# Negation of the first nine units moved to VectorE, and three blocks of a ahead of the output's part in one late slot

## The diff under test

For units 0 to 8 (NEG0 = 9) neg is made by VectorE, right after its comparison of row 0; from unit 9 on by GpSimd as before. In slot NU + 1 = 73, the slot of the last V product, TensorE does blocks 0, 1 and 2 of a of chunk 68 ahead of the output's part of chunk 66, where they came behind it.

```diff
@@ constants
     WARM = 11
+
+    NEG0 = 9
@@ tensor engine, slots
                 probs_v(s - 2)
                 qk(s + 1)
+                columns_of(n, 0, (0, 1, 2, 3)[:4 - len(late_blocks(n))])
                 if s == NU + 1:
                     output(n - 2)
-                columns_of(n, 0, (0, 1, 2, 3)[:4 - len(late_blocks(n))])
                 wait(pe, xraw_done, min(s - 1, NU))
                 turn_hidden(n - 1)
@@ gpsimd
             def negate(u):
-                if not unit(u):
+                if not unit(u) or u < NEG0:
                     return
@@ vector
+            def negate(u):
+                if u >= NEG0:
+                    return
+                dve.wait_ge(kth_ready, 2 * u + 2)
+                wait(dve, e_ready, 2 * (u - 2) + 2)
+                V.tensor_scalar(neg[:, u % 2, :, :], best[:, u % 2, :, 0:TOPK:TOPK - 1], -SCALE, None, ALU.mult
+                                ).then_inc(neg_ready, 1)
@@ vector, slots
                 find(s, 3)
                 below(s, 0)
+                negate(s)
             invert(NU - 1)
```

## The computation

```python
# q, k, v: (4, 8, 576, 64); top_k = 32; d_model 512, d_ff 1536
scores = scale * np.matmul(q, k.transpose(0, 1, 3, 2))
kth = np.partition(scores, -top_k, axis=-1)[..., -top_k:-top_k + 1]
scores = np.where(scores >= kth, scores, -1000000000.0)
scores = scores - np.max(scores, axis=-1, keepdims=True)
attn = np.exp(scores)
attn = attn / (np.sum(attn, axis=-1, keepdims=True) + 1e-09)
x = np.matmul(attn, v).astype(np.float32)
x = np.ascontiguousarray(x.transpose(0, 2, 1, 3)).reshape(B * S, H * D)
a = x @ w_a
b = x @ w_b
out = (a * b @ w_out).astype(np.float32)
```

## Where the time went without the edit

| | |
|---|---|
| median of 3 runs | 807.97 us (807.71 to 808.32) |
| the profiled execution | 808.93 us, its span 806.8 us |
| PE busy | 769.0 us (95%) |
| DVE busy | 739.9 us (92%) |
| ACT busy | 663.5 us (82%) |
| POOL busy | 505.5 us (63%) |
| DMA | 119.17 MB, mean 148 GB/s |

### Profiler output for the unedited kernel

The page is one execution under the profiler, slowest core; times in us unless marked ns, Lnnn a source line. Parts: engine busy times, 40 slices in busy tenths (PEclk is TensorE's granted clock), DMA queues, the critical chain, the costliest instruction groups (busy, mean ns, idle before and its releaser), DMA issues.

```text
span 806.8 us, 18458 instructions
## 1 busy us (share of the span) xinstructions
PE 769.0 (95%) x5963; PEld 689.6 (85%) x5963; DVE 739.9 (92%) x1594; ACT 663.5 (82%) x1626; POOL 505.5 (63%) x560
## 2 busy tenths in 40 slices
PE   5457999999999999999999999999999999999998
PEld 4346888999989898988888889989998888888987
DVE  8999999999999999999999999999999999999500
ACT  6888988888788888888888888888788888888822
POOL 4999876666565566666656566666655565655532
PEclk7558999999999999999999999999999999999999
DMA  7765854434644344445644443453464434443562
GB/s 186 182 173 163 286 187 144 133 107 139 179 143 139 125 137 141 138 148 146 180 137 136 122 139 113 139 140 109 152 171 125 138 126 138 125 135 118 170 216 85
DMA packets 117246, 119.17 MB, mean 148 GB/s; under 512 B 61856, under 2 KB 80288, under 8 KB 117152
## 3 DMA queue, kind: packets, MB, share of 16 engines
q1 hardware_dynamic: 116880, 117.93, 48.4%
q10 hardware_dynamic: 272, 0.07, 0.0%
HBM read 108.53 MB, written 9.44 MB: 146 GB/s over the span
## 4 chain that ended last, share of the span: by engine, by line
PE 91%; ACT 3%; POOL 2%; issue 2%; DMA 1%; SPq 1%; POOLq 0%; ACTq 0%
PE ps L595 39%; PE ps L627 19%; PE ps L564 10%; PE ps L546 9%; PE ps L530 9%; PE ps L606 3%; DMA stage<-in_w 1%; PE ps L496 1%; PE ps L507 1%; POOL w_lo L869 1%; POOL scores L914 1%; ACT w_hi L669 1%; ACT scores L713 0%; ACT scores L753 0%; ACT keep L729 0%
## 5 line engine op out<-in xcount | busy, mean ns | idle before, releaser
L990 DVE MAX8 best<-work 128x8 f32<-128x576 f32 x432 | 304.4, 747 | 0.0
L914 POOL TENSOR_TENSOR scores<-scores,keep 128x576 f32<-128x576 f32 x144 | 205.7, 1431 | 38.9 <-ACT keep L729 38.5
L1007 DVE MATCH_REPLACE8 work<-best,work 128x576 f32<-128x576 f32 x288 | 212.0, 745 | 0.0
L595 PE MATMUL ps<-w_hi,x_hi 128*128 128x384 f32 x576 | 203.3, 353 | 1.1 <-issue 1.1
L595 PE MATMUL ps<-w_hi,x_lo 128*128 128x384 f32 x576 | 195.4, 339 | 0.0
L921 POOL TENSOR_TENSOR ab<-ab 128x384 f32<-128x384 f32 x72 | 73.3, 1019 | 165.5 <-ACT ab L787 165.5
L595 PE MATMUL ps<-w_lo,x_hi 128*128 128x384 f32 x432 | 146.6, 339 | 0.0
L761 ACT COPY probs_t<-ps 128x512 f32<-128x512 f32 x144 | 81.9, 587 | 50.4 <-PE ps L546 49.5
L595 PEld LDWEIGHTS ps<-w_hi,x_hi 128*128 128x128 f32 x576 | 108.9, 189 | 15.6 <-issue 12.5
L753 ACT ACTIVATE scores<-scores,inverse 128x576 f32<-128x576 f32 x144 | 115.9, 806 | 0.0
L738 ACT ACTIVATE scores<-scores,neg 128x576 f32<-128x576 f32 x144 | 114.3, 820 | 1.7 <-POOL scores L914 1.4
(11 more groups left out here) (68 smaller groups left out, 1304.2 us busy)
## 6 DMA issues: line engine op xcount, KB each, us to landing
wo_lo<-x_scratch SPq DMA_DIRECT2D x69, 768.0 KB, 4.5
wb_lo<-x_scratch SPq DMA_DIRECT2D x70, 384.0 KB, 4.2
stage<-in_w SPq DMA_DIRECT2D x36, 256.0 KB, 3.1
x_scratch<-k_t SPq DMA_DIRECT2D x18, 256.0 KB, 2.6
k_rows<-in_k SPq DMA_DIRECT2D x32, 128.0 KB, 4.7
v_rows<-in_v SPq DMA_DIRECT2D x32, 128.0 KB, 2.5
out<-stage SPq DMA_DIRECT2D x16, 256.0 KB, 4.4
q_rows<-in_q SPq DMA_DIRECT2D x63, 64.0 KB, 3.6
```

The source lines that it names most:

```text
L595: last = mm(ps_ab[which], x[:, g % 2, kb, :], w, start=(kb == 0 and m == 0), stop=(kb == KB - 1 and m == 2))
L914: V.tensor_tensor(row, row, keep[:, j, :], ALU.add).then_inc(mask_done, 1)
L990: ins = V.max(best[:, u % 2, j, 8 * r:8 * r + 8], src)
L1007: V.match_replace(out=work[:, j, :], in_to_replace=best[:, u % 2, j, 8 * r:8 * r + 8], in_values=src, imm_value=NEG).then_inc(chain, 1)
```

## Measured

Change in run time: -0.16%.

The changed kernel takes 806.51 us (median of 12 runs), the kernel before 807.92 us in the same runs: a ratio of 0.9984, 95% interval 0.9977 to 0.9992.

What follows compares the result with a forecast made beforehand. TensorE was taken to bound the kernel from about 90 us on; 807.97 us less 1.2 us for the filled end gap, with near nothing for the negation, gave 806.8 us, 8 times in 10 between 805.8 and 807.8.

Steps and rivals of the forecast that it cites:

- Which wait it was: Slot of the last V product: TensorE's 1.24 us gap before the output's part fits low output weights landing in 4.5 us.
- That the nine matmuls fit: Same slot: nine ready matmuls of a take 1.6 us, output starts about 0.35 us later; gain about 1.2 us.
- The moved negation: Filling stage: frees GpSimd 0.41 us a unit, mostly lost waiting for ScalarE's sign pass; gain 0 to 0.4 us.
- The rival, that VectorE would wait behind GpSimd: Last three moved negations each wait 1.2 us, VectorE 3.6 us late; end near 808.5 us; slower given 0.06.
- The rival's other term: VectorE's slots have some 1.9 us of slack, into which it would come 3.6 us late.

## Looking back

### Why the time came out near the forecast

**The main cause: a 1.24 us wait of TensorE for a reload of weights was filled with work that was ready.** In the slot of the last V product (probabilities times v) the output's part of chunk 66 waited until 772.02 us. With the three blocks of a, the first product of chunk 68, ahead of it and nothing else changed, the kernel took 807.5 us against 808.46 us (ratio 0.9986, 0.9977 to 0.9994), and the stretch from the start of that V product to the last copy shrank from 34.23 to 32.94 us. The whole change showed 32.97 us there and a ratio of 0.9984.

**Which wait it was.** The prediction inferred from an "issue" wait and a median landing of 4.5 us that the transfer of low output weights was what came last. That held: with this reload left out, in the old order, the gap was gone, the stretch took 32.95 us and the kernel 807.26 us against 808.46 us. In the trace of before the transfer had been issued at 767.46 us, once the output before it was done with the only buffer, and landed 4.5 us later, at 771.96.

**That the nine matmuls fit.** The forecast was 1.6 us of work over a gap of 1.24 us, the output's part 0.35 us later than before relative to the V product. It was 0.39 us later, with no idle time, and nothing behind it came late: the last copy came 1.26 us earlier relative to the V product. That it fitted hung on the transfer, which was at hand 0.5 us ahead of its use (issued at 766.08, 4.4 us to land, used at 771.02); another one 7 us later in the trace of before took 6.3 us.

**The moved negation.** The forecast gave it a gain of 0 to 0.4 us, near nothing in the sum, as GpSimd's freed time would fall into a wait for ScalarE. With the negation of the first nine units (neg, made by one multiplication of four elements in each partition) on VectorE and the old order, the kernel took 807.91 us against 808.46 us, a ratio of 0.9993 with an interval (0.9984 to 1.0002) that takes in both nothing and 1.3 us; the size stays unresolved. In unit 5 the freed time did become idle time of GpSimd: before, it multiplied for 0.44 us and later waited 0.74 us for ScalarE; after, its two maskings waited 0.39 us for VectorE and 0.41 us for ScalarE. The traces say more for small than for large. From VectorE's first comparison of row 0 to the output's part with which the steady stage begins near 92 us (91.27 - 17.55 = 73.72 us in the changed kernel) it is 74.16, 73.59 and 74.26 us in three kernels where GpSimd makes neg (the order alone, the reload left out, the order with all later tiles moved by 32 bytes), and 73.72, 73.95, 74.24 and 73.81 us in four where VectorE does: no separation beyond the spread of single executions. Only the trace of the kernel before is outside, with 75.27 us, and it alone has TensorE's granted clock at half from 83 to 86 us. So of the 2.65 us by which the traces of before and after differ at the last copy, 1.26 us are the new order. The other 1.39 us come from ahead of the steady stage: TensorE was 0.78 us ahead at the first matmul of b in this slot (82.24 against 83.02), and the twelve matmuls there took 3.06 us in place of 3.88 us at the half clock. Counted from VectorE's first comparison, that first matmul came after 64.6 to 65.4 us in the four kernels with the old negation and after 64.7 to 65.2 us in the four with the new one, and the half clock did not come at this place in any of the seven other traces. Neither part can be credited to the negation.

In the kernel with the order alone the clock stayed full at the same place behind a longer idle time:

```profile
82.78 0.41 PE L595 MATMUL ps<-w_hi,x_hi 128*128 128x384 f32 x1 [1.40 <-issue]
```

So the length of that last wait doesn't decide it alone. Nor is a fall special to one kernel: earlier in the filling stage every trace has the half clock, at places that differ. From 70 to 72 us the granted clock is 0.50 in the traces of before and after, and 1.00 in the six others, of either way to make neg. The Trainium skill, in "TensorE: Matmul & The Clock Gate", section "HAM oscillation — how this bites in real kernels", describes a kernel whose clock falls again and again behind waits for data that are longer than the ones here. The half clock behind 1.11 us of idle time is such a fall, behind a shorter wait; the full clock behind 1.40 us is not.

**The rival, that VectorE would wait behind GpSimd.** It was priced at 1.2 us in each of three units, with VectorE 3.6 us late. The mechanism is there, in one unit. VectorE's timeline of the kernel before, unit 6, then that of the changed kernel, and GpSimd's of the changed kernel:

```profile
79.97 1.14 DVE L1022 TENSOR_SCALAR keep<-scores,best 128x576 f32<-128x576 f32 x1
81.03 1.41 DVE L990 MAX8 best<-scores 128x8 f32<-128x576 f32 x2
```

```profile
79.72 0.74 DVE L1024 TENSOR_SCALAR keep<-scores,best 128x576 f32<-128x576 f32 x1
80.39 1.24 DVE L1032 TENSOR_SCALAR neg<-best 128x4 f32<-128x4 f32 x1
81.54 1.41 DVE L992 MAX8 best<-scores 128x8 f32<-128x576 f32 x2
```

```profile
78.87 2.73 POOL L871 TENSOR_TENSOR k_t<-stage,w_hi 128x512 fp32r<-128x512 f32 x2
```

The multiplication of four elements in each partition took 1.24 us while GpSimd did a split, and about 0.16 us in the other eight units. The three other kernels in which VectorE makes neg show the same, once in nine, in the same unit (1.23 to 1.26 us). The next search began 0.51 us later than in the trace of before (81.54 against 81.03), and this was gone by unit 7 (92.22 against 92.49). The Trainium skill, in "SBUF — State Buffer", section "Who interferes with whom", says that VectorE in a mode that uses both ports and GpSimd shut each other out for a whole instruction; the trace agrees as to the wait, 1.24 us instead of 0.16 us, and doesn't show the mode. It also shows why the rival failed: in units 5 and 7 VectorE's comparison had itself waited for GpSimd's last split (it took 1.45 and 0.98 us), and the multiplication came directly behind it, with no split left to wait for. The price per wait was near (1.24 - 0.16 = 1.08 us against 1.2 us), the count of three was not: it was one. The rival's other term, some 1.9 us of slack of VectorE in a slot, isn't borne out by the rows of mid-kernel: VectorE is busy there for 274.04 of 280 us, which leaves about 0.2 us a slot. With one wait it was not put to the test.

**The size.** Forecast were 1.2 us less and 806.8 us; measured were 1.3 us less (0.6 to 1.9 us) and 806.51 us. About 1.2 us for the order are shown by two experiments; that the negation adds near nothing agrees with the runs, but they don't exclude a gain of up to 1.3 us.

### What to carry to other kernels

When a wait of the bounding engine (the one that sets the time) names no engine, add the issue time of the last transfer into the waiting operand to its usual landing time; if that gives the end of the wait, either an independent piece of work put ahead or the transfer taken away should remove it, and both did here. Before a difference between two traces is credited to a change, cut each trace at an event behind which nothing differs but the edit, and compare stretches, not absolute times. An experiment that adds a tile should reserve it last, or the moved tiles become a second change.

### What the runs showed of the hardware that was not expected

A tile of 32 bytes in a partition that nobody uses, reserved ahead of most tiles that TensorE reads, made the kernel with the new order 0.27% slower (ratio 1.0013 against 0.9986 to the kernel before, intervals apart): the typical slot went from 10.15 to 10.19 us, and the stretch from the first to the last of 66 V products from 672.45 to 674.41 us, with the same instructions and TensorE busy in both. With the tile reserved last and used by GpSimd, slots were 10.15 us. Which of the moved tiles matters, and why, wasn't tried.

An instruction of VectorE on four elements in each partition took 1.24 us instead of 0.16 us while GpSimd was in a split, in one of nine units and in the same one in all four kernels that have it.
